# A two-layer kernel's last accumulators leave in four transfers, and six small VectorE operations are placed anew

## What was changed

It has two parts. In the last pair of all the 14 pieces get another order, which finishes the banks one after the other; ScalarE copies each bank when it is done (`copy_last`), and SyncE sends each with a transfer of its own: 256, 256, 256 and 128 KB. The order after is

```diff
     def final_order():
-        order = [(f, c) for f in (0, 1) for c in range(NCH - 1)]
-        order += [(1, NCH), (1, NCH + 1), (0, NCH - 1), (1, NCH - 1)]
-        return order + [piece for piece in pieces_of(WT - 1) if piece not in order]
+        order = [(0, 0), (0, 1), (0, 2), (1, 0), (1, 1), (1, 2), (1, 3), (0, 3)]
+        return order + [(f, c) for c in range(NCH, chunks(WT - 1)) for f in (1, 0)]
+
+    LAST_BANKS = [(c, min(c + 2, chunks(WT - 1))) for c in range(0, chunks(WT - 1), 2)]
...
-            for i, (a, b) in enumerate(((0, NCH), (NCH, chunks(T)))):
+            for i, (a, b) in enumerate(LAST_BANKS):
                 sp.wait_ge(o_copied, 2 * T + i + 1)
                 sp.dma_start(out[T * WIDE + a * P:T * WIDE + b * P, :].rearrange("(b p) c -> p b c", p=P),
                              out_sb[:, a:b, :]).then_inc(out_stored, 16)
-            sp.wait_ge(out_stored, STORED * (WT - 1) + 32)
+            sp.wait_ge(out_stored, STORED * (WT - 1) + 16 * len(LAST_BANKS))
...
+            def copy_last(i):
+                a, b = LAST_BANKS[i]
+                if i == 0:
+                    act.wait_ge(out_stored, STORED * (WT - 1))
+                act.wait_ge(last_bank_done, i + 1)
+                copy(out_sb[:, a:b, :].rearrange("p n c -> p (n c)"),
+                     ps[:, 4 + i, 0:(b - a) * C]).then_inc(o_copied, 1)
...
-            copy_out(WT - 1, 0)
-            copy_out(WT - 1, 1)
+            for i in range(len(LAST_BANKS)):
+                copy_last(i)
...
                 if last and p in (3, 5):
                     wc_sum(p // 2 - 1, 2)
                     wc_sum(p // 2 - 1, 3)
+                if last and p == 4:
+                    wc_low(0, 0)
+                if last and p == 6:
+                    xc_sum(T + 1, 3)
                 combine(h[:, 2, 0:n], s7, s7_ready, "p5", n1, n, B, c22_ready)
...
-                    if p in (4, 5, 6):
-                        wc_low(*((0, 0), (0, 1), (1, 0))[p - 4])
+                    if p == 4:
+                        xc_sum(T + 1, 1)
+                    if p in (5, 6):
+                        wc_low(*((0, 1), (1, 0))[p - 5])
                 g_low(n1, 0)
...
                     if p in (3, 5):
                         xc_sum(T + 1, p - 3)
-                        xc_sum(T + 1, p - 2)
...
-                first = (1 if late else 0) == f
+                first = order.index((f, c)) < order.index((1 - f, c))
...
+                if r == N2 - 1:
+                    if i in [max(order.index((e, d)) for e in (0, 1) for d in range(*bank)) for bank in LAST_BANKS]:
+                        last.then_inc(last_bank_done, 1)
-                if i in (order.index((1, NCH - 1)), len(order) - 1):
+                elif i in (order.index((1, NCH - 1)), len(order) - 1):
                     last.then_inc(h_used, 1)
```

More of the change, by code:

```diff
@@ L297, in build @@
         h_used = sem("h_used")
+        last_bank_done = sem("last_bank_done")
         o_copied = sem("o_copied")
@@ L555, in copy_out @@
             def copy_out(T, i):
+                n = half(T)
                 act.wait_ge(h_used, 2 * PAIRS2 * (T + 1) - (1 if i == 0 else 0))
@@ L558, in copy_out @@
                     act.wait_ge(out_stored, STORED * T)
[L559 to L565, removed]
+                copy(outT_sb[:, i, :, 0:n], ps[:, 4 + 2 * i:6 + 2 * i, 0:n]).then_inc(o_copied, 1)
+            def copy_last(i):
[5 more added lines that the diff above has]
+                     ps[:, 4 + i, 0:(b - a) * C]).then_inc(o_copied, 1)
             act.wait_ge(const_ready, 1)
```

## The program it belongs to

```python
N, C, F1, F2 = 6016, 256, 2048, 1536
a = softmax((k/|k|).T @ (q/|q|) / tau)      # 256 x 256, norms over the 6016 tokens
x = v @ a                                   # 6016 x 256
h = x @ w_in                                # first layer, 2048 wide
g = where(h >= 1, h, where(h <= -1, 0, (h + 1)**2 / 4))
x = g @ w_out
xn = x / sqrt(mean(x*x, -1) + 1e-6) * rms_g # second layer, 1536 wide
out = (silu(xn @ w_gate) * (xn @ w_val)) @ w_out2
```

## The kernel as it stood

| | us |
|---|---|
| median of 3 runs | 1087.36 (1086.76 to 1087.36) |
| the profiled execution | 1086.54 |
| its span in the trace | 1084.8 |
| TensorE busy | 1076.8 (99%) |
| VectorE busy | 869.8 (80%) |
| ScalarE busy | 801.4 (74%) |
| granted TensorE clock | 0.999 of full |

### Its profile

One profiled execution on the slowest core, in us unless ns is written; L12 is line 12 of the kernel. 1 busy time (PEld: TensorE's weight loads), 2 busy tenths in 40 slices (PEclk: granted clock), 3 DMA queues, 4 the chain that ended last, 5 costly groups with the idle time before them and its releaser, 6 DMA issues.

```text
span 1084.8 us, 14324 instructions
## 1 busy us (share of the span) xinstructions
PE 1076.8 (99%) x4948; PEld 908.7 (84%) x4948; DVE 869.8 (80%) x1273; ACT 801.4 (74%) x1150; POOL 2.3 (0%) x13
## 2 busy tenths in 40 slices
PE   9999999999999999999999999999999999999998
PEld 8888888888888888888888888888888888888998
DVE  6798987887887887889898888787877878777665
ACT  6599898898898898898986675667567557556554
POOL 0000000000000000000000000000000000000000
PEclk9999999999999999999999999999999999999999
DMA  9912012012012010022231010120111102011012
GB/s 348 316 25 39 1 39 40 0 40 39 1 40 34 1 40 1 1 64 74 59 111 41 1 39 20 20 55 22 36 20 40 19 2 54 1 20 20 1 21 54
DMA packets 109595, 48.77 MB, mean 45 GB/s; under 512 B 85331, under 2 KB 99283, under 8 KB 109523
## 3 DMA queue, kind: packets, MB, share of 16 engines
q1 hardware_dynamic: 109522, 47.86, 16.0%
HBM read 35.52 MB, written 12.32 MB: 44 GB/s over the span
## 4 chain that ended last, share of the span: by engine, by line
PE 96%; DVE 1%; ACT 1%; issue 1%; DMA 0%; SPq 0%; DVEq 0%; ACTq 0%
PE ps L1304 17%; PE ps L1305 17%; PE ps L1306 17%; PE ps L1324 8%; PE ps L1325 7%; PE ps L1326 7%; PE ps L1345 5%; PE ps L1346 5%; PE ps L1347 5%; PE ps L1378 4%; PE ps L1260 1%; PE ps L1370 1%; PE ps L1368 1%; PE ps L1366 1%; DVE g_lo L832 1%
## 5 line engine op out<-in xcount | busy, mean ns | idle before, releaser
L441 ACT ACTIVATE s<-ps 128x512 f32<-128x512 f32 (+1 forms) x360 | 210.2, 588 | 34.7 <-PE ps L1306 20.8
L1304 PE MATMUL ps<-xc_hi,wc_hi 128*128 128x512 f32 (+1 forms) x504 | 195.0, 387 | 0.0
L1305 PE MATMUL ps<-xc_lo,wc_hi 128*128 128x512 f32 (+1 forms) x504 | 194.3, 386 | 0.0
L1306 PE MATMUL ps<-xc_hi,wc_lo 128*128 128x512 f32 (+1 forms) x504 | 194.3, 386 | 0.0
L1324 PE MATMUL ps<-g_hi,wo_hi 128*128 128x512 f32 (+1 forms) x384 | 148.6, 387 | 0.9 <-DVE g_lo L832 0.9
L441 ACT ACTIVATE h_hi<-cg 128x512 fp32r<-128x512 f32 (+1 forms) x144 | 87.8, 621 | 83.1 <-DVE cg L935 80.4
L1326 PE MATMUL ps<-g_hi,wo_lo 128*128 128x512 f32 (+1 forms) x384 | 148.1, 386 | 0.0
L1325 PE MATMUL ps<-g_lo,wo_hi 128*128 128x512 f32 (+1 forms) x384 | 148.0, 386 | 0.0
L816 DVE TENSOR_TENSOR h_sb<-ps,s 128x512 f32<-128x512 f32 (+1 forms) x144 | 97.7, 679 | 51.4 <-PE ps L1306 50.6
L832 DVE TENSOR_TENSOR g_lo<-h_sb,g_hi 128x1024 fp32r<-128x1024 f32 (+1 forms) x96 | 115.0, 1198 | 12.1 <-ACT g_hi L441 11.1
L915 DVE TENSOR_TENSOR h_lo<-cg,h_hi 128x512 fp32r<-128x512 f32 (+1 forms) x144 | 97.4, 676 | 28.2 <-ACT h_hi L441 25.0
(11 more groups left out here) (124 smaller groups left out, 1854.7 us busy)
## 6 DMA issues: line engine op xcount, KB each, us to landing
y_scratch<-y_sb SPq DMA_DIRECT2D x10, 512.0 KB, 3.0
xraw<-y_scratch SPq DMA_DIRECT2D x10, 512.0 KB, 4.2
out_dram<-outT_sb SPq DMA_DIRECT2D x80, 64.0 KB, 1.9
vstage<-in_v_dram SPq DMA_DIRECT2D x64, 64.0 KB, 2.4
qk_sb<-in_q_dram SPq DMA_DIRECT2D x7, 512.0 KB, 11.2
qk_sb<-in_k_dram SPq DMA_DIRECT2D x7, 512.0 KB, 12.6
wo_raw<-in_moe_w_out_dram SPq DMA_DIRECT2D x7, 512.0 KB, 9.9
w_in_raw<-in_moe_w_in_dram SPq DMA_DIRECT2D x4, 512.0 KB, 10.0
```

The costliest lines, as they stand in the source:

```text
L441: return nc.scalar.activation(dst, src, ACT.Copy, **kw)
L1304: nc.tensor.matmul(dst, w_h, x_h, start=p in ("p1", "p2", "p7"), stop=False, skip_group_check=True)
L1305: nc.tensor.matmul(dst, w_h, x_l, start=False, stop=False, skip_group_check=True)
L1306: nc.tensor.matmul(dst, w_l, x_h, start=False, stop=True, skip_group_check=True).then_inc(made[p], 1)
```

## Expected

The prediction took TensorE's own sequence (96% of the chain of waits) and the tail behind its last matmul as the bound. Tail 1.2 plus spreading 0.96 make 2.16 us: 1087.36 - 2.16 = 1085.2, range 1084.3 to 1086.4.

## Timing with the edit

New time over old: 0.9981, so close to no change.

The changed kernel takes 1085.10 us (median of 17 runs, 1084.8 to 1085.88), the kernel before 1087.36 (17 runs): a ratio of 0.9981, 95% interval 0.9974 to 0.9987, or 2.26 us less. Once more on another occasion it took 1084.87 against 1087.24, 2.37 less. The prediction had 1085.2.

The account below looks back on a forecast made before the run.

Parts of the forecast that it names:

- The tail: Behind the last matmul: new piece order and four copies and transfers bring the last data 1.19 us sooner; taken as 1.2.
- Landing of 128 KB: Last transfer, bank 7: lands 2.1 us behind its issue.
- one stream of 350 GB/s: Last transfers: data of the first and second move without a gap, 896 KB in 2.63 us before the change.
- The wait at place 7: TensorE, last pair: the piece at place 7 waits for the fourth low part of h, costing 0.05 us.
- The spreading: VectorE's operations moved in the last tile, p = 4 to 7: removes TensorE's waits for late `g_low`, gaining 0.96 us.
- The sum of the four distances: TensorE, first matmuls behind p5 from p = 3 to p = 7: near 37.0 us apart in all.
- The new wait in p = 7: TensorE in p = 7, after `xc_sum(3)` moves into p = 6: a wait of 0.3 us and a restart.
- an undisturbed pair: TensorE, one pair of the last tile without waits: 9.13 us, 0.203 for each of 45 matmuls.
- The sum: Whole kernel: 1.2 for the tail plus 0.96 for the spreading, 2.16 us off the median.
- transfers one behind the other's landing: Rival, last four transfers: each begins only when the last has landed; 1090.2 us with no gain from spreading; chance 0.03.
- all waits gone: Rival, last tile: the late chain of p = 7 is 0.3 quicker, spreading gives 1.5; 1084.5 us; chance 0.21.
- the late chain keeps its hold: Rival, p = 4 to 7: waits move instead of going, spreading gives 0 to 0.5; 1085.9 us; chance 0.24.

Follow-up runs that it names:

- the repetition: The changed kernel, the same program, timed again on another occasion beside the kernel before: 1084.87 us against 1087.24, ratio 0.9980.

## Afterwards

### Why the prediction was right

**The tail.** Forecast 1.19 with the 0.05 for the wait already paid, which is 1.24 counted from the last matmul on; measured 1.28. Copy of 256 columns: 0.39 forecast, 0.38 measured. Landing of 128 KB: 2.1 against 2.0. Data of bank 6 from 0.94 behind its issue: here 1080.35 to about 1081.26, 0.91. That the two transfers share one stream of 350 GB/s was the reading that mattered; by it the order gives 0.3 to 0.4 and the smaller last copy and transfer the rest, and both showed. The fit of the Trainium skill ("DMA: Bandwidth & Descriptors", its fixed cost of about 2.0 us and bytes over 436 GB/s) had 2.3 for the 128 KB; the trace has 2.0. The page gives that fit for transfers issued by the GpSimd path, and these are issued by SyncE. That it met the 2.9 of the 384 KB was luck: with nothing ahead of it the same transfer took 2.5, where the fit still says 2.9. The page's advice to coalesce does not hold at the end of this kernel: the tails with four transfers were 3.18 and 3.53, with two 4.06 and 4.46, each with the new order and the old.

**The wait at place 7.** I took 0.05, between 0 and a full restart. It was the full one: the piece came 0.01 late (1077.63 where 1077.62 was due) and the next matmul 0.22 behind it in place of 0.12. This is the term that was undersized, by 0.06.

**The spreading.** Forecast positions less the 0.62 of this execution, against the rows above: `g_low` in p = 4 to 7 forecast at 510.98, 520.33, 529.53 and 539.00, measured 510.96, 520.30, 529.48 and 538.93; the third combine of p = 4 at 513.11, measured 513.11. The sum of the four distances was forecast at 37.01 and came as 36.94, in the repetition as 37.21. The new wait in p = 7 was forecast at 0.3 and came as 0.24 (the step to 540.70 is 0.44 where 0.20 is usual); the other 0.05 by which 9.40 exceeds 9.12 is a partial restart at p = 6 (531.30, shown as 0.41).

Two things in it were wrong and did no harm. I moved `wc_low(0, 0)` as a part that was needed; it was needed for nothing that the runs show. And I took 9.13 for the one length of an undisturbed pair. It is 9.30 where TensorE runs at its slower pace, as in the repetition, whose first two distances were 9.30 and 9.29 with the same program. That the profiled executions of both kernels ran at the faster pace from p = 3 to p = 7 was luck: one pair at the slower pace would have moved the 37.0 by 0.18.

**The sum.** 2.16 forecast: 0.91 on TensorE (0.96 less the 0.05) and 1.24 in the tail. Measured 0.84 and 1.28, and 2.26 by the medians. On TensorE the distances gave 1.13 and the rest took 0.29 back: 0.11 for the restart at p = 7, 0.10 at place 7, and about 0.1 for the slower pace, which held from 541 to 547 us in this execution. That the sum came so near is in part luck, since terms that were off by 0.05 to 0.1 cancel. The rivals: transfers one behind the other's landing did not happen (the last was issued 0.50 behind the one before it and landed 2.0 behind its issue); all waits gone would have asked for no wait in p = 7; that the late chain keeps its hold was true of p = 7, and of p = 5 as much as before.

### What to carry to other kernels

Behind the last matmul look at the bytes still to be moved, not only at the last copy: order the work so that finished accumulators leave under the matmuls, and let the last one be the smallest. A wait is worth what the instruction costs at its next place, so follow a moved instruction through the pairs behind it until the chain meets TensorE again. Moving work out of a late chain can be undone by a gap that no wait explains; before dropping such a version, try it with one small instruction more, and look where the gap went. Before reading a difference of 2% between two stretches of single executions as a wait, compare the steps from matmul to matmul.

### What the runs showed of the hardware

- A wait of 0.01 us cost TensorE 0.11: 0.12 between matmuls of 256 columns became 0.22 after it, as 0.20 became 0.31 for 448 columns. At 531.30 it was half of it, 0.25 in place of 0.20.
- TensorE has two paces for the same matmuls of 448 columns without a wait, 0.2027 and 0.2067 us apart, at a granted clock of 1.00 in both. They hold for stretches of several us and fall elsewhere in each execution; what sets them stays open.
- The data of a second transfer follow those of the first without a gap, and the landing time contains what is ahead: 384 KB landed 2.9 us behind their issue with 512 KB just ahead, 2.5 without.
- VectorE had gaps with no wait that explains them, of 0.25 to 0.46 us, in sixteen cases over fourteen executions, all at its instructions number 832, 960 and 1216, and each with an 8 KB packet of an instruction queue as the instruction behind it ended. One more memset ahead moved them to another instruction. The Trainium skill ("Runtime: NRT & Kernel Launch", on instruction fetch mechanics) says that instructions are fetched in blocks and that crossing from one to the next is mostly hidden. Places that lie multiples of 128 instructions apart, and the packet there, fit that, and in these sixteen cases the crossing was not hidden. Why it shows at these crossings and not at the others, and whether the fetch itself holds the instruction up, no run here shows.
